# Gate products of nine token tiles in four column groups of TensorE, with one transpose and a sum by VectorE

## The diff under test

For the nine tiles inside the loop, the gates become the stationary matrix: chunk c (128 x 16) sits in the column group that begins at column 32c, the turned x2 chunk c moves past it (128 columns), and the four products land, not accumulated, in rows 32c to 32c+15 of `ps_p`. ScalarE copies that 128 x 128 block into the first chunk of `x2T`, TensorE transposes it back into the next 128 columns of `ps_p`, and VectorE adds the four column blocks into the 16 logits. The three turns move from steps 1, 3, 5 to steps 0, 3, 6, the products from 2, 4, 6 to 1, 4, 7, and the transposes back come in steps 2, 5, 8; the copies and sums of the other engines move accordingly. The last three tiles stay as they were.

```diff
--- before.py
+++ after.py
@@ -220,6 +220,7 @@
             "wout_hi_made", "wout_lo_made", "gates_in", "h_made", "abs_h_made", "num1", "num2",
             "num3", "ln_made", "r0_made", "dr_made", "nr_made", "g_made", "g_hi_made", "g_lo_made", "down_made", "acc_made",
             "x2_act", "x2_dve", "x2_turned", "x2T_made", "logit_ps", "logit_made"))
+        parts_copied, logits_turned = sem("parts_copied"), sem("logits_turned")
         dq_made, tri_made, sidx_copied = sem("dq_made"), sem("tri_made"), sem("sidx_copied")
         spreads, slots_known, wspread_made, wtable_ps, weights_made = map(sem, (
             "spreads", "slots_known", "wspread_made", "wtable_ps", "weights_made"))
@@ -658,6 +659,16 @@
                     mm = pe.matmul(bank[:, 0:2 * E], x2T[m % 2 if last else 0][:, c, :], gates[:, c, :], start=(c == 0), stop=(c == CD - 1))
                 mm.then_inc(logit_ps, 1)
 
+            def quarter_logits(g, m):
+                pe.wait_ge(x2T_made, GT * g + m + 1)
+                for c in range(CD):
+                    mm = pe.matmul(ps_p[c * 32:c * 32 + 2 * E, 0:P], gates[:, c, :], x2T[0][:, c, :], start=True, stop=True)
+                mm.then_inc(logit_ps, 1)
+
+            def turn_logits(g, m):
+                pe.wait_ge(parts_copied, GT * g + m + 1)
+                pe.transpose(ps_p[:, P:2 * P], x2T[0][:, 0, :], ident[:]).then_inc(logits_turned, 1)
+
             def mlp_step(g, f, first=False, last=False):
 
                 if f + 3 < NF:
@@ -667,10 +678,12 @@
                 mlp_down(g, f, first)
                 if f == NF - 1 and not last:
                     mlp_up(g + 1, 2)
-                if not first and f in (1, 3, 5):
-                    turn_x2(g - 1, f // 2)
-                if not first and f in (2, 4, 6):
-                    tile_logits(g - 1, f // 2 - 1)
+                if not first and f in (0, 3, 6):
+                    turn_x2(g - 1, f // 3)
+                if not first and f in (1, 4, 7):
+                    quarter_logits(g - 1, f // 3)
+                if not first and f in (2, 5, 8):
+                    turn_logits(g - 1, f // 3)
 
 
             for par in range(2):
@@ -908,6 +921,10 @@
                 act.activation(logits[:, bass.ds(GT * g + m, 1), :], bank[:, 0:2 * E].rearrange(
                     "p (o n) -> p o n", o=1), ACT.Copy).then_inc(logit_made, 1)
 
+            def copy_parts(g, m):
+                act.wait_ge(logit_ps, GT * g + m + 1)
+                act.activation(x2T[0][:, 0, :], ps_p[:, 0:P], ACT.Copy).then_inc(parts_copied, 1)
+
             def mlp_step(g, f, first=False):
                 if not (first and f < 2):
                     hi_of_g(*((g, f - 2) if f >= 2 else (g - 1, f - 2 + NF)))
@@ -929,8 +946,8 @@
                             act.wait_ge(x_out[par], 16 * START + 32 * PAIRS)
                     for b in WOUT_AT[f]:
                         hi_of_wout(b)
-                if not first and f in (5, 7, 9):
-                    copy_logits(g - 1, (f - 5) // 2)
+                if not first and f in (4, 7, 10):
+                    copy_parts(g - 1, (f - 4) // 3)
 
             exp_scores(PAIRS - 1, STEPS - 1)
             from_hidden(0, 0)
@@ -1176,6 +1193,12 @@
                 dve.tensor_copy(x2T[m % 2 if last else 0][:].rearrange("p c n -> p (c n)"),
                                 last_bank[m] if last else ps_p[:]).then_inc(x2T_made, 1)
 
+            def sum_logits(g, m):
+                dve.wait_ge(logits_turned, GT * g + m + 1)
+                dve.tensor_reduce(logits[:, bass.ds(GT * g + m, 1), :].rearrange("p o n -> p (o n)"),
+                                  ps_p[:, P:2 * P].rearrange("p (c n) -> p n c", c=CD)[:, 0:2 * E, :], AX.X,
+                                  ALU.add).then_inc(logit_made, 1)
+
             def mlp_step(g, f, first=False):
                 if not (first and f < 1):
                     divide(*((g, f - 1) if f >= 1 else (g - 1, NF - 1)))
@@ -1185,8 +1208,10 @@
                 if first:
                     for b in WOUT_AT[f]:
                         lo_of_wout(b)
-                if not first and f in (4, 6, 8):
-                    copy_turned(g - 1, (f - 4) // 2)
+                if not first and f in (3, 6, 9):
+                    copy_turned(g - 1, (f - 3) // 3)
+                if not first and f in (5, 8, 11):
+                    sum_logits(g - 1, (f - 5) // 3)
 
             from_hidden(0, 0)
             for f in range(AHEAD):
```

## The program it belongs to

```python
x = attention(q, k, v, proj)                     # (1536, 512)
h = x @ w_in                                     # (1536, 2048)
g = P(h) / (Q(h) + 1e-6)                         # cubic over quadratic in |h|
x = g @ w_out                                    # (1536, 512)
logits = x @ w_gate                              # (1536, 8)
e_idx = argmax(logits); gate_w = softmax(logits)[e_idx]
eom = sigmoid(x @ w_output_gate)                 # (1536, 8)
out = gate_w * eom[e_idx] * (relu(x @ w1[e_idx]) @ w2[e_idx])
```

## Where the time went without the edit

| | before |
|---|---|
| median of 3 runs | 811.42 us |
| the profiled execution | 813.46 us, span 811.4 us |
| PE busy over the span | 783.9 us (97%) |
| DVE / ACT / POOL busy over the span | 661.2 / 589.9 / 346.4 us |
| mean granted TensorE clock | 0.989 |
| 335 to 365 us: PE / DVE / ACT busy | 30.00 / 25.03 / 20.49 of 30 us, clock 1.00 |
| waits of PE from 270 to 545 us | 2.0 us for GpSimd at the last step, 1.0 us "issue" |
| ACT idle ahead of the logits copy L908 | 13.7 us in 10 times |
| L526 MATMUL (two column groups) x1152 | 277 ns each, from start to end |

### Profiler output for the unedited kernel

One profiled execution on the slowest core, in us unless ns is written; L12 is line 12 of the kernel. 1 busy time (PEld: TensorE's weight loads), 2 busy tenths in 40 slices (PEclk: granted clock), 3 DMA queues, 4 the chain that ended last, 5 costly groups with the idle time before them and its releaser, 6 DMA issues.

```text
span 811.4 us, 16573 instructions
## 1 busy us (share of the span) xinstructions
PE 783.9 (97%) x5050; PEld 677.5 (83%) x5050; DVE 661.2 (81%) x1101; ACT 589.9 (73%) x1046; POOL 346.4 (43%) x319
## 2 busy tenths in 40 slices
PE   8999999999999999999999999987999999999995
PEld 6888888888889799999999999966888888888884
DVE  5777777777777999877787887847999999999972
ACT  4666766766767888767676776731898898988873
POOL 5366465465453422222222222212357675575452
PEclk9999999999999999999999999988999999999998
DMA  5667687788776200100000010055781114416930
GB/s 129 136 148 170 139 192 164 134 183 177 144 182 203 50 1 1 40 1 1 17 22 0 0 39 0 0 184 172 270 293 54 36 41 147 137 45 228 365 124 1
DMA packets 75236, 88.64 MB, mean 109 GB/s; under 512 B 34355, under 2 KB 51459, under 8 KB 75204
## 3 DMA queue, kind: packets, MB, share of 16 engines
q1 hardware_dynamic: 72004, 80.11, 37.2%
q0 software_dynamic: 3040, 8.13, 3.2%
q10 hardware_dynamic: 160, 0.00, 0.0%
HBM read 108.82 MB, written 8.18 MB: 144 GB/s over the span
## 4 chain that ended last, share of the span: by engine, by line
PE 87%; DVE 4%; ACT 2%; DMA 2%; issue 2%; POOL 1%; DVEq 0%; POOLq 0%; ACTq 0%
PE ps_s L599 16%; PE ps_t L774 12%; PE ps_s L751 11%; PE ps_t L617 10%; PE ps_o L526 9%; PE ps_t L512 7%; PE ps_o L617 5%; PE ps_s L497 4%; PE ps_s L499 3%; PE ps_s L760 2%; PE ps_p L475 2%; PE ps_p L482 1%; DVE mask_st L1046 1%; PE ps_p L658 1%; PE ps_o L734 1%
## 5 line engine op out<-in xcount | busy, mean ns | idle before, releaser
L1494 POOL TENSOR_TENSOR g_lo<-num_b,g_hi 128x384 fp32r<-128x384 f32 x64 | 65.8, 1028 | 204.0 <-ACT g_hi L894 115.4
L599 PE MATMUL ps_s<-xT,win_hi 128*128 (+1 forms) x512 | 132.8, 340 | 0.0
L1051 DVE TENSOR_REDUCE row_max<-ps_s 128x1 f32<-128x768 f32 x96 | 91.0, 948 | 44.8 <-PE ps_s L499 44.7
L1331 DVE TENSOR_TENSOR w_lo<-w_raw,w_hi 128x1024 fp32r<-128x1024 f32 x76 | 124.8, 1700 | 1.8
L818 ACT ACTIVATE probs<-ps_s,exp_bias,exp_scale 128x768 f32<-128x768 f32 x96 | 95.4, 994 | 9.1 <-DVE exp_bias L1063 8.9
L599 PEld LDWEIGHTS ps_s<-xT,win_hi 128*128 128x128 f32 x512 | 92.3, 188 | 3.6 <-issue 0.2
L824 ACT ACTIVATE probsT<-ps_t 128x384 f32<-128x384 f32 x96 | 47.3, 493 | 58.5 <-PE ps_t L512 58.2
L599 PE MATMUL ps_s<-xT,win_lo 128*128 (+1 forms) x256 | 86.1, 337 | 0.0
L512 PE MATMUL ps_t<-ident,probs 128*128 128x128 f32 x576 | 80.3, 276 | 0.5 <-DVE probsT L1077 0.5
L962 ACT ACTIVATE w_hi<-w_raw 128x1024 fp32r<-128x1024 f32 x76 | 76.7, 1062 | 1.5 <-DMA w_raw<-in_moe_w_dram 1.4
L526 PE MATMUL ps_o<-probsT,v_raw 128*64 128x128 f32 x1152 | 76.3, 277 | 0.7 <-DVE probsT L1077 0.6
(11 more groups left out here) (210 smaller groups left out, 1902.3 us busy)
## 6 DMA issues: line engine op xcount, KB each, us to landing
w_raw<-in_moe_w_dram SPq DMA_DIRECT2D x152, 512.0 KB
xT<-x_st SPq DMA_DIRECT2D x32, 192.0 KB, 4.3
scale_row<-row_inverse_scratch SPq DMA_DIRECT2D x32, 191.8 KB, 3.8
win_raw<-in_moe_w_in_dram SPq DMA_DIRECT2D x16, 256.0 KB, 4.0
wout_raw<-in_moe_w_out_dram SPq DMA_DIRECT2D x16, 256.0 KB, 5.2
qk_raw<-in_q_dram SPq DMA_DIRECT2D x16, 192.0 KB, 3.3
qk_raw<-in_k_dram SPq DMA_DIRECT2D x16, 192.0 KB, 4.0
v_raw<-in_v_dram SPq DMA_DIRECT2D x16, 192.0 KB, 3.4
```

Source lines behind the costliest of these rows:

```text
L599: mm = pe.matmul(h_bank[f % 4], a[w], xT[:, c, blocks, l, :], start=(c == 0 and n == 0), stop=(c == CD - 1 and n == 2))
L1051: dve.tensor_reduce(row_max[:, c:c + 1], ps_s[c % 2][:, :, 0:HALF], AX.XY, ALU.max).then_inc(maxed, 1)
L1331: dve.tensor_tensor(w1_lo[par][:, c, :], w1_raw[:, c, :], w1_hi[par][:, c, :].bitcast(F32), ALU.subtract).then_inc(w1_lo_made, 1)
```

## A guess before measuring

TensorE was taken to bound the kernel; the new block, edges and transpose sum to 0.55 to 0.85 us per tile against 0.81, most likely 0.06 saved, 0.5 us over nine tiles: 810.9 us, range 809.2 to 812.8.

## On the chip

Change in run time: -0.23%.

The changed kernel took 810.49 us (median of 21 runs, 807.67 to 812.2) beside 812.34 us for the kernel before (21 runs, 810.82 to 814.03). The ratio is 0.9977, 95% interval 0.9968 to 0.9985: 1.9 us less, with an interval of 1.2 to 2.6 us. The profiled execution took 809.69 us, its span is 807.7 us.

A forecast was written before the change was run, and what follows sets the result against it.

The forecast's parts named there:

- Only TensorE's sequence counts: Between 275 and 505 us TensorE is busy without a gap, so time moves by its own sequence's change, nine times over.
- The old products cost 0.81 us per tile: The eight instructions of one tile's gate products were taken to hold TensorE from 344.25 to 345.06, 0.81 us.
- The new block of eight narrow products: 0.46 to 0.67 us: Eight products in four column groups on TensorE: 0.43 us, or 0.22 if four groups run together twice as well, plus edges.
- The pitch of 0.054 us: Distance between starts of the 24 attention products in two column groups, taken as the price of each new narrow product.
- The edges, 0.24 us: Extra TensorE time for entering and leaving the column groups, read off the attention products: 0.24 us per block.
- The transpose back costs 0.09 us, perhaps 0.09 more as a block of its own: One TensorE transpose per tile, a step after the products: 0.09 us from four taking 0.36, perhaps 0.09 more.
- VectorE would have the turned tile ready in time, with 0.4 us to spare: With the order moved up one step, the copy ends near 339.3 and TensorE asks after 339.64: about 0.4 us slack.
- The way to a slower kernel: Slack used up, TensorE stands some 0.5 us per tile, edges double: 9 times 0.7 us, about 818 us; slower by over 0.5%: 0.06.
- ScalarE's wider and VectorE's added work is free: Per tile VectorE gains one short sum and ScalarE a wider copy; both have idle time, so no cost was counted.

## Afterwards

### Why the prediction was right in its direction and range, and short in its size

The main cause: TensorE sets the time of the MLP, and the change shortened its own sequence by 2.47 us (196.02 to 193.55 us over the stretch with the nine tiles), because the products of four chunks stream through four column groups at once. With all four added up in one column group and the rest as in the change, the kernel took 814.92 us instead of 810.49, and was slower than before the change (ratio 1.0038).

- **Only TensorE's sequence counts** was the frame of the prediction. It held. TensorE runs there at full clock (granted 1.00, which is the 2.4 GHz level) and waits 0.9 us in all between 275 and 530 us. With the new order alone, the old products kept, the stretch stayed at 196.02 us and the time at that of before (0.9995, interval 0.9983 to 1.0007).
- **The old products cost 0.81 us per tile.** From their first start to the next product it was 0.81 us. A step of the MLP, taken from the first of its second-matrix products to that of the next step, lasted 5.09 us with them and 4.19 with no gate work, so they cost 0.90: the products behind the block also lose 0.1 us. A new block has the same lateness behind it, so this cancelled.
- **The new block of eight narrow products: 0.46 to 0.67 us**, by whether four groups stream twice as well as two, or no better. Measured 0.44 between its neighbours (0.67 us from the last product before it to the first behind it, less the usual 0.23), 0.54 with the late start behind. This was the lower bound. The prediction took about 0.75 us as likeliest for the block and the transpose together, of 0.55 to 0.85, and by that measure, without the late start, they took 0.53. This is the step that was mis-sized: the block of eight takes 0.34 us with four column groups, 0.55 with two and 0.98 with one. The pitch of 0.054 us was taken from the attention products, which run in two groups. It is not what an instruction costs to issue; it is two groups sharing about 0.11 us, the pitch that one group has by itself, and four groups share it too.
- **The edges, 0.24 us**, what entering and leaving the column groups costs, taken from the attention block. With the products issued twice, eight more instructions cost 0.22 us, which leaves 0.32 us of the 0.54 for edges, or 0.22 without the late start behind that the old block had too. That term was right. The entry shows part of it: the profile has the stationary matrix of an ordinary product loading while the one ahead still streams, but that of the first column-group product only from 340.87 us on, when the product itself starts, 0.33 us after the last full-width product instead of 0.23. The Trainium skill, in "TensorEngine Tiling (Array Packing)", section "Key Properties", says that a change of tiling mode drains TensorE, and that tiles load and multiply independently of each other. The trace agrees with the second: 0.98, 0.55 and 0.34 us with one, two and four groups. It fits the first, with 0.10 us more at the entry, but doesn't show the array empty, as the ends of products are modelled in it. The Trainium skill, in the same page's section "Theoretical Speedup", gives up to 4x where the small dimension is at most 32. The streams alone come near that, from about 0.87 us (an estimate, eight times the 0.109 between starts in one group) to 0.22; the whole with its edges comes to 2.1x (1.15 to 0.54 us).
- **The transpose back costs 0.09 us, perhaps 0.09 more as a block of its own.** Measured 0.09 in all: the step with it takes 4.28 us, where 4.19 is usual. The second 0.09, feared for a block of its own, was not there. Together with the block this makes 0.63 us against 0.90, 0.27 saved per tile, where the prediction had between 0.26 saved and 0.04 lost and took 0.06 as likeliest: just outside its better end.
- **VectorE would have the turned tile ready in time, with 0.4 us to spare.** It had: its copy ended at 339.88 us, and TensorE, by its usual pitch, was ready for it about 340.77, 0.9 us later. The predicted margin was too small mainly because the turn, moved ahead, also delays TensorE by 0.42 us before it asks. TensorE showed no wait for VectorE or ScalarE in the loop. The way to a slower kernel, 0.5 us of standing at each tile with edges at double cost, did not come about.
- **ScalarE's wider and VectorE's added work is free.** It was: 0.28 instead of 0.18 us on ScalarE, 0.21 us new on VectorE per tile, and the stretch shortened by just what TensorE's own steps saved (nine times 0.274 is 2.47 us).

So the predicted 0.5 us of gain was 2.47 us in the trace and 1.9 us (1.2 to 2.6) in the times. That the predicted 810.9 us is so near the 810.49 measured is partly luck: the median of the kernel before came out higher in the larger sample, 812.34 instead of 811.42 us. The difference is the better measure, and it was put at a fifth of what the trace has.

### What to carry to other kernels

Where a small product has a few stationary columns, put its chunks into different column groups and let them stream together: it pays by the number of groups, here 0.98, 0.55 and 0.34 us for one, two and four, but each such block in a full-width neighbourhood paid about 0.2 us more in edges than an ordinary one. So small blocks are worth gathering: eight more instructions in the same block added only 0.22 us to its 0.54. In one group the same swap was a loss. When a price is taken from a similar block, ask what it is made of: 0.054 us per instruction was a shared stream, not a floor, and dividing it again would have given the answer. In a loop that TensorE fills, measure by the distance of two fixed instructions around the block: it resolved 0.01 us per step, where ten runs with a spread of 3 us could not tell 0.5 us from nothing.

### What the runs showed of the hardware

- The eight instructions of a tile don't start one by one: the trace has four of them starting within 0.03 us, and the other four a tenth of a microsecond later. The timeline of TensorE after, cut at 340.90 us and then at 341.02 us (the last row of each answer; the same start, with the number of instructions begun by then):

```profile
340.87 0.30 PE L665 MATMUL ps_p<-x2T,gates 128*16 128x128 f32 x4
```

```profile
340.87 0.41 PE L665 MATMUL ps_p<-x2T,gates 128*16 128x128 f32 x8
```

  An fp32 product is two instructions, and the code issues the products chunk by chunk. That all four chunks start their first instruction, and then all their second, would fit, but the trace doesn't name the chunk of a row, so it isn't shown.
- A single full-width transpose among full-width products cost 0.09 us and no edge, while the block in four column groups cost 0.32 us of edges for 0.22 us of work. Of these edges 0.10 us is at the entry, about 0.12 at the exit, and 0.10 is lost by the products behind, as it was behind the old full-width block.
